# Squares and inverses of the spread factors taken by halves among the last gate copies, and a low part placed between the pair products

### What does this kernel compute?

```python
mag = sqrt(a_re*a_re + a_im*a_im)
scale = minimum(mag, 0.999) / (mag + 1e-6)          # normalised complex gate a
for t in range(768):                                # 4 batches, 8 heads, head size 48
    S = a[t] * S + k[t] v[t]^T                      # S is complex
    y[t] = q[t] . real(S)
x = (x @ w_a) * (x @ w_b) @ w_out                   # 3072 tokens, 384 -> 1536 -> 384
out = x; e = argmax(x @ w_gate)                     # for tokens with x @ w_skip > 0:
out += softmax(x @ w_gate)[e] * relu(x @ w1[e]) @ w2[e]
```

### What does the change do?

ACT's `squares2` and `inverse2` are cut into halves. In step 9 the first half's squares stand between the two gate copies; at the end of step 9 stand the second half's squares and the first half's inverse; after step 10 stands the second half's inverse. On DVE `low_part(2)` moves from ahead of `blocks()` to a place inside `pairs()`, behind three of its four first products; the last slot, which has no preparation, keeps it alone. The number of instructions and their shapes stay the same.

```diff
--- before.py
+++ after.py
@@ -443,19 +443,20 @@
                 after(w, 5 + i)
                 act.activation(gim[L, par, 0, x], gim[L, par, 0, x], ACT.Exp, scale=-1.0).then_inc(s["r0"], 1)
 
-            def squares2(w, par):
-                for i, x in enumerate(PARTS):
-                    act.wait_ge(s["prodd"], 2 * w + i + 1)
-                    act.activation(gre[L, x], tp[L, 0, x], ACT.Square).then_inc(s["sq2"], 1)
-                    act.activation(gim[L, par, 0, x], tp[L, 1, x], ACT.Square).then_inc(s["sq2"], 1)
-
-            def inverse2(w, par):
-
-                for i, x in enumerate(PARTS):
-                    act.wait_ge(s["norm2"], 2 * w + i + 1)
-                    mark(act.activation(gim[L, par, 0, x], gre[L, x], ACT.Ln))
-                    after(w, 7 + i)
-                    act.activation(gim[L, par, 0, x], gim[L, par, 0, x], ACT.Exp, scale=-1.0).then_inc(s["nr0"], 1)
+            def squares2(w, par, i):
+
+                x = PARTS[i]
+                act.wait_ge(s["prodd"], 2 * w + i + 1)
+                act.activation(gre[L, x], tp[L, 0, x], ACT.Square).then_inc(s["sq2"], 1)
+                act.activation(gim[L, par, 0, x], tp[L, 1, x], ACT.Square).then_inc(s["sq2"], 1)
+
+            def inverse2(w, par, i):
+
+                x = PARTS[i]
+                act.wait_ge(s["norm2"], 2 * w + i + 1)
+                mark(act.activation(gim[L, par, 0, x], gre[L, x], ACT.Ln))
+                after(w, 7 + i)
+                act.activation(gim[L, par, 0, x], gim[L, par, 0, x], ACT.Exp, scale=-1.0).then_inc(s["nr0"], 1)
 
             def slot(b, par):
                 u, static = number(b, par)
@@ -564,15 +565,19 @@
                     rows_out()
                 for n in range(LEAD, NF1):
                     gate(n, 0)
+                    if n == NF1 - 3:
+                        prep(squares2, 0)
                     gate(n, 1)
                     t = n - LEAD - 1
                     if has_last and 1 <= t <= CU:
                         logits(t - 1)
                     if has_last and 0 <= t < CU:
                         turned(t)
+                    if n == NF1 - 3:
+                        prep(squares2, 1)
+                        prep(inverse2, 0)
                     if n == NF1 - 2:
-                        prep(squares2)
-                        prep(inverse2)
+                        prep(inverse2, 1)
 
 
             act.preload_act_table_set("natural_log_exp_and_others")
@@ -583,8 +588,10 @@
                 root(0, 0, i)
             for i in range(2):
                 inverse(0, 0, i)
-            squares2(0, 0)
-            inverse2(0, 0)
+            for i in range(2):
+                squares2(0, 0, i)
+            for i in range(2):
+                inverse2(0, 0, i)
             slots_of(slot, NU)(act)
 
 
@@ -650,13 +657,14 @@
                     mark(dve.memset(halves(g0)[:, :, 0, 0], 1.0))
                     link(dve.memset(halves(g1)[:, :, 0, 0], 0.0))
 
-                def pairs():
+                def pairs(between):
 
                     re, im = (g.rearrange("p (n i) -> p i n", i=2) for g in (g0, g1))
                     m = [[t_[:, x * (COLS // 2):(x + 1) * (COLS // 2)] for x in range(2)] for t_ in (t0, t1)]
                     mark(dve.tensor_tensor(m[0][0], re[:, 0], re[:, 1], ALU.mult))
                     mark(dve.tensor_tensor(m[0][1], im[:, 0], im[:, 1], ALU.mult))
                     mark(dve.tensor_tensor(m[1][0], re[:, 0], im[:, 1], ALU.mult))
+                    between()
                     link(dve.tensor_tensor(m[1][1], im[:, 0], re[:, 1], ALU.mult))
                     mark(dve.tensor_tensor(re[:, 1], m[0][0], m[0][1], ALU.subtract))
                     link(dve.tensor_tensor(im[:, 1], m[1][0], m[1][1], ALU.add))
@@ -763,9 +771,9 @@
                     dve.wait_ge(s["q_made"], 4 * w + 2 * i + 1)
                     dve.tensor_tensor(q[:, x], q[:, x], t0[:, x], ALU.mult).then_inc(s["q_made"], 1)
 
-                def blocks():
+                def blocks(between=lambda: None):
                     first_gates()
-                    pairs()
+                    pairs(between)
                     for n in range(1, BLK // 2):
                         next_pairs(n)
                     block_totals()
@@ -863,8 +871,10 @@
                 masked(2)
                 scaled()
                 added(2)
-                low_part(2)
-                blocks()
+                if not static or u < NU - 1:
+                    blocks(lambda: low_part(2))
+                else:
+                    low_part(2)
                 state(2)
                 spreads()
                 last()
```

### What does the profiler show before the change?

One profiled execution on the slowest core, in us unless ns is written; L12 is line 12 of the kernel. 1 busy time (PEld: TensorE's weight loads), 2 busy tenths in 40 slices (PEclk: granted clock), 3 DMA queues, 4 the chain that ended last, 5 costly groups with the idle time before them and its releaser, 6 DMA issues. The chain is left out here.

```text
span 1140.3 us, 15039 instructions
## 1 busy us (share of the span) xinstructions
PE 902.4 (79%) x5652; PEld 804.0 (71%) x5652; DVE 780.9 (68%) x1215; ACT 374.7 (33%) x650; POOL 188.6 (17%) x156
## 2 busy tenths in 40 slices
PE   0004897899699969969996997899699980399997
PEld 0004786788588869858885886788588860399997
DVE  5999779779778877977788787779630006176672
ACT  4023213422442433234334424422322222154451
POOL 1522011012111100210120021002011115311101
PEclk9999879799799979989997999899799995599999
DMA  8215121041104102210411141011001118566750
GB/s 249 62 42 172 47 73 47 23 115 53 45 22 143 40 27 73 92 52 16 142 36 39 40 124 40 27 36 42 15 21 49 35 42 320 175 200 206 233 168 23
DMA packets 48970, 97.11 MB, mean 85 GB/s; under 512 B 4902, under 2 KB 39224, under 8 KB 48896
## 3 DMA queue, kind: packets, MB, share of 16 engines
q1 hardware_dynamic: 32656, 72.91, 20.1%
q10 hardware_dynamic: 13680, 18.68, 5.8%
q0 software_dynamic: 2560, 4.51, 1.1%
HBM read 83.70 MB, written 15.77 MB: 87 GB/s over the span
## 5 line engine op out<-in xcount | busy, mean ns | idle before, releaser
L909 POOL TENSOR_TENSOR s_gsb<-s_asb,s_bsb 128x384 f32<-128x384 f32 x96 | 113.1, 1178 | 707.0 <-ACT s_bsb L478 707.0
L247 PE MATMUL ps<-s_wo,s_gsb 128*128 128x384 f32 x576 | 200.6, 487 | 0.0
L273 PE MATMUL ps<-s_qk 48*128 48x128 f32 x384 | 51.3, 351 | 172.3 <-DVE s_qk L764 166.8
L273 PEld LDWEIGHTS ps<-s_qk 48*128 48x128 f32 x384 | 38.1, 239 | 183.4 <-issue 114.6
L247 PEld LDWEIGHTS ps<-s_wo,s_gsb 128*128 128x128 f32 x576 | 106.2, 190 | 53.1 <-POOL s_gsb L909 0.3
L478 ACT COPY s_asb<-ps 128x384 f32<-128x384 f32 x96 | 46.0, 479 | 130.3 <-PE ps L233 126.9
L233 PE MATMUL ps<-s_xh,s_wah 128*128 128x384 f32 x288 | 84.2, 403 | 1.2 <-DVE s_xl L812 1.2
L478 ACT COPY s_bsb<-ps 128x384 f32<-128x384 f32 x96 | 45.8, 477 | 83.1 <-PE ps L233 83.1
L233 PE MATMUL ps<-s_xl,s_wah 128*128 128x384 f32 x288 | 69.6, 352 | 0.0
L233 PE MATMUL ps<-s_xh,s_wbh 128*128 128x384 f32 x288 | 68.7, 347 | 0.0
L233 PE MATMUL ps<-s_xh,s_wal 128*128 128x384 f32 x288 | 68.3, 347 | 0.0
(11 more groups left out here) (190 smaller groups left out, 2082.5 us busy)
## 6 DMA issues: line engine op xcount, KB each, us to landing
s_wo<-in_w_out ACTq DMA_DIRECT2D x95, 192.0 KB, 2.4
e_w1s<-in_w SPq DMA_DIRECT2D x8, 1536.0 KB, 6.4
e_w2s<-in_w SPq DMA_DIRECT2D x8, 1536.0 KB, 7.2
s_gre<-in_are_t SPq DMA_DIRECT2D x16, 336.0 KB, 3.4
s_gim<-in_aim_t SPq DMA_DIRECT2D x8, 672.0 KB, 5.4
s_qk<-in_k_t SPq DMA_DIRECT2D x8, 672.0 KB, 7.3
s_qk<-in_q_t SPq DMA_DIRECT2D x8, 672.0 KB, 5.3
s_vt<-in_v_t SPq DMA_DIRECT2D x8, 576.0 KB, 6.6
```

The lines of the kernel that those rows point to most:

```text
L247: mm = pe.matmul(ps[:, DOWN + t, 0:DM], gsb[:, n % 2, t * P:(t + 1) * P], wo[:, f % WO_BUFS], start=(f == 0), stop=(f == NF1 - 1))
L273: mm = pe.matmul(ps[:, SC + v, pr * CH:(pr + 1) * CH], lanes(kf, pr, j, v), lanes(qf, pr, j, v), start=(c == 0), stop=(c == 1))
L909: pool.tensor_tensor(gsb[:, x % 2], asb[:, x % 2], bsb[:, x % 2], ALU.mult).then_inc(s["g_ready"], 1)
```

### How fast was the old version?

| | us |
|---|---|
| median of 3 runs (1144.68 to 1148.02) | 1144.72 |
| the profiled execution, device time | 1142.17 |
| its span in the trace | 1140.3 |

### What was predicted before the run?

Bound: PE from S (when scores(0)'s second half can start) to low_part(2), then DVE and ACT. Savings of 16.5 (odd), 12.3 (even) and 3.1 us (slot 0), 31.9 us, give 1110.3 profiled, median about 1113; range 1103 to 1122.

### Did it help?

New time over old: 0.9693, so faster.

The changed kernel takes 1113.03 us (median of 4 runs, 1108.24 to 1116.40); the kernel before, with one more run beside it, 1146.37 us (4 runs, 1144.68 to 1155.28). The ratio is 0.9693, with a 95% interval of 0.9658 to 0.9728. The profiled execution took 1112.78 us, with a span of 1111.0. Lines behind L445 have moved: `spread` now ends with L719, the norm is L753, the first instruction of `factors` L759, its last L772, `low_part` L820.

The account below looks back on a forecast made before the run.

Parts of the forecast that it names:

- two chains: Each slot is a PE chain from S to low_part(2), then a DVE and ACT chain to the next S.
- DVE's part: first_gates and three products go into DVE's idle time ahead of low_part(2); the spreads end 3.11 us earlier.
- The cover: DVE idle time left ahead of low_part(2), 0.5 us; any excess makes the input of PE's step 4 late.
- ACT's part: Squares and inverses run earlier around step 10; L751 starts 4.9 us earlier in even slots, 6.3 in odd ones.
- POOL's products: Step 10's product now meets DVE busy in factors(0): 0.8 us in each of seven slots, possibly 1.0.
- PE's gaps: PE idle before scores(0): first half 1.5 us in even, about 0 in odd slots; second half about 5.
- The clock: Falls in PE's second gap instead of the first, its cost unchanged; range 1 us per slot either way, 7 us.
- the clock's price: Half clock on PE until some 6.1 us after S, taken to cost about 3.0 us in each of seven slots.
- the rival in which the clock stays up: First-half matmuls behind down(10) keep the clock from falling before S: 21 us more gain, 1092 us; 5%.
- The slower rival: ACT holds PE before up(11, 0) beyond 1.0 us spare; with 8 us hold 24 us lost, 1169 us; 3%.

Follow-up runs that it names:

- e1_dve_alone: Only the DVE part of the change, ACT's squares and inverses all after step 10 as in the kernel before: 1143.31 us, ratio 0.999 to the kernel before.
- e2_act_alone: Only the ACT part of the change, DVE doing low_part(2) ahead of all of blocks as in the kernel before: 1129.84 us, ratio 0.9863.
- e3_two_products_less: The changed kernel with POOL's products of steps 10 and 11 cut to 8 of 384 columns: 1103.05 us, ratio 0.9626 to the kernel before.
- e4_filler: The changed kernel with 26 extra unused matmuls on PE between the halves of scores(0), slots 1 to 7: 1105.22 us, ratio 0.9667.
- e7_low_after_pairs: The changed kernel with low_part(2) behind all six instructions of pairs, not behind the third: 1109.48 us, ratio 0.9667 to the kernel before.

### Why was the prediction right?

The forecast was 1113 us, the measured median 1113.03; by the slots it was a saving of 31.9 us and 32.2 us came. The mechanism was the one forecast, two chains that had to be shortened together. The sum hides errors that cancel: even slots gained 3.6 us each and not 4.1, odd ones 6.2 and not 5.5, slot 0 2.8 and not 3.1. Point by point:

- **DVE's part.** `low_part(2)` to `factors(0)` was to lose 4.9 us in even slots, lost 5.1; 6.3 in odd, lost 6.4; 3.9 in slot 0, lost 3.5. The cover was to be 0.5 us, it is 0.4. That this gain needs ACT's new order was argued from the idle time before the norm, and `e1_dve_alone` shows it.
- **ACT's part.** The copies of step 10 moved as worked out: the first stands at 580.67 in slot 4, some 1.4 us after PE's product was there (36.2 us behind `low_part(2)`, as before), and `up(11, 0)` started at 582.28 without a wait. In slot 0 PE did wait, for 2.5 us instead of 1, inside its gap. `e2_act_alone` gave 15 us where 16 were expected of this part by itself.
- **POOL's products.** One more hit of 0.8 us: `factors(0)` to S is 0.6 to 0.7 us longer. `e3_two_products_less` shows the cause and 0.73 us for each. The Trainium skill's rule (SBUF — State Buffer, "Who interferes with whom") fits the trace as an exclusive lock. In slot 4 the product of step 10 runs from 581.59 to 582.61; L761 starts 0.20 us into it and ends 0.82 us behind it, where it takes 0.96 us alone. So DVE waits for the rest of the product: by that the whole 1.0 us would be the most that one can cost, and 0.7 to 0.8 us is what they did cost. A product that starts while DVE is busy is itself longer: 1.66 us in step 11, behind L770.
- **PE's gaps.** 1.5 and about 0 us predicted for the first half, 1.2 and 0 measured; 5 for the second, 5.2 to 5.4.
- **The clock.** It falls in the second gap and not in the first, as assumed, and is low for about as long behind S. It shifted between the kinds of slots, the stretch behind S got 0.8 us longer in even slots and 0.4 shorter in odd ones, as the clock came back at S + 6.5 to 6.9 and at S + 4.6 to 5.4 (before: 4.7 to 5.0 and 5.8 to 6.1). The sum of both, 1.2 us in slots 1 to 6, is well inside the 1 us per slot that the range took. But the 3.0 us per slot given as the clock's price was too large: `e4_filler` measures 0.8 and 1.6. The prediction took half of the low stretch as the price, as if PE led through all of it; in `e4_filler` PE meets ACT's copy instead. So the rival in which the clock stays up had the wrong size: about 8 us (4 slots by 0.8, 3 by 1.6) and not 21. As the term was left out of the sum it did no harm.
- **The slower rival.** It needed a hold of PE well beyond 1 us before `up(11, 0)`; the only such hold is in slot 0, 2.5 us. Alternating copies with squares and inverses costs ACT nothing: in slot 3 each copy starts before the activation ahead of it ends (480.88 + 0.84 = 481.72 for the square, 481.61 for the Ln; 482.48 + 0.85 = 483.33 for the Exp, 483.23 for the copy).

That the number came out to 0.03 us is luck. Besides the errors above that cancel, a run of this kernel lies anywhere from 1108 to 1117 us; its two traced executions differ by 4.5 us, and their slot 0 by 5.7. And the median of the kernel before moved from 1144.72 to 1146.37 us, so that by the medians the gain is 33.3 us where 31.9 were forecast.

### What carries over to other kernels?

Where two engines meet at a hand-over, look at the idle time on both sides before costing a change on one: what DVE alone gained could not be told from zero, and what both gained was more than the sum. Count which instruction another engine's work will meet once the idle time that took the meeting is gone. And judge an edit on PE by what it leaves around it: filling an idle gap with work from the stretch behind it cost 21 of the 33 us that the change had gained, until other work was put in its place.

### What did the runs show of the hardware?

- Moving 3.2 us of matmuls forward over S made the kernel 21 us slower, because the granted clock, once it had fallen at S or just behind, stayed at 1.2 GHz for 13 to 17 us in slots 2 to 6, and not to 5 to 7 us behind S. The engine was at work or in short waits in that time: in slot 2 busy 2.59, 1.05, 2.44, 3.00 and 3.00 us of each 3 from 309 to 324. With a further 2.1 us of matmuls among them it fell in one slot of six.
- A DVE instruction with one operand in PSUM (`low_part(2)`, 0.56 us) is not lengthened by a POOL product beside it; one with both in SBUF is, by 0.7 to 0.8 us (`e7_low_after_pairs`, L667 1.76 us, in the same place). The Trainium skill (SBUF — State Buffer, "Who interferes with whom") says so: with at most one SBUF input, and outside the modes that take both ports, a VectorE instruction doesn't contend with GpSimd.
- Slot 0 takes 102.8 to 110.8 us in thirteen profiled executions, though the work in it hardly changes. Two executions of the same kernel took 105.1 and 110.8. In the second PE's matmuls of chunks 1 and 2 of slot 0 had the durations of the lower clock throughout, in the first those of the higher clock from about 129 to 136 us. The first two lines are of the first execution, the last two of the second:

```profile
128.38 2.26 PE L301 MATMUL ps<-s_vt,s_att 128*128 128x48 f32 x16
131.42 1.06 PE L308 MATMUL ps<-s_zst,s_gim 112*128 112x96 f32 x8
...
130.31 3.54 PE L301 MATMUL ps<-s_vt,s_att 128*128 128x48 f32 x16
135.43 1.91 PE L308 MATMUL ps<-s_zst,s_gim 112*128 112x96 f32 x8
```

That fits the difference but no run here isolates it. The profile's PEclk reads 1.00 in both up to the first recorded fall (135.9 and 206.5 us), also where the matmuls have the longer durations: there the durations tell the clock, and PEclk doesn't.
